# Attention pairs of blocks: two-block rounds, a third round in flight, and a new memory layout

## The diff under test

The attention's blocks are pipelined in rounds of two. In round g TensorE makes the scores of both blocks of group g, the heads of group g-3, the identity products of group g-2, and one third of the next pair's transposes of q and k. There are six buffers of logits, four PSUM banks of scores (bank 7 among them) and one bank of heads. VectorE, ScalarE and GpSimd follow in the same rounds. The memory of the attention is laid out anew, so that the units behind the first six can be loaded piece by piece before the attention is over: the first when all q and k are transposed, the second when the logits of block 41 are done, the third in two halves. The six early units follow each other without a gap, and the zeros are written later, by one transfer that waits for the first fetched rows; GpSimd waits for it ahead of its loop over the tiles.

```diff
@@ -34,6 +34,10 @@
     NPAIR = B * PAIRS
     UPB = PAIRS * QB
     HALF = QB // 2
+    GROUPS = B * (H // 2) * QB // 2
+    GPP = QB // 2
+    NB = 6
+    LAG = 2
     GLOB = 32
     WIN = 2 * P
...
@@ -147,20 +151,27 @@
         raw_qk = [[view(QB, P) for _ in range(2)] for _ in range(2)]
         v_own, v_win, qT, kT = [[None, None] for _ in range(4)]
-        v_own[0], v_win[0], qT[0], kT[0] = view(2, QB, HD), view(2, QB - 2, HD), view(S), view(QB, WIN)
-        bias8 = view(H, BCOLS)
-        assert GENERAL_AT <= top[0] - 2 * BCOLS
-        prob = [view(2, WIN) for _ in range(4)]
+        bias_low = view(H - 2, BCOLS)
+        qT[0], kT[0], v_own[0], v_win[0] = view(S), view(QB, WIN), view(2, QB, HD), view(2, QB - 2, HD)
+        assert top[0] >= EARLY_HALF * UNIT // 2
+        general_from = top[0]
+        prob = [view(2, WIN) for _ in range(NB)]
         probT = [view(2, 2, P) for _ in range(2)]
-        general_end = top[0]
-        v_win[1], v_own[1], qT[1], kT[1] = view(2, QB - 2, HD), view(2, QB, HD), view(S), view(QB, WIN)
+        v_win[1] = view(2, QB - 2, HD)
+        bias_high = view(2, BCOLS)
+        general_end = X_AT - QB * WIN - S - 2 * QB * HD
+        top[0] = general_end
+        v_own[1], qT[1], kT[1] = view(2, QB, HD), view(S), view(QB, WIN)
...
@@ -365,7 +376,7 @@
         def halves(n):
-            return 2 if n > 2 * E + RING2 else 1
+            return 2 if n > 2 * E + RING2 or n == EARLY + 2 else 1
         def loaded(n):
@@ -377,7 +388,7 @@
         def score_bank(u, h):
-            return bank[1 + (2 * u + h) % 3]
+            return (bank[1], bank[2], bank[3], bank[7])[2 * (u % 2) + h]
...
@@ -468,7 +478,10 @@
                 to, of = weights(units[n]), W[layer, which][e].rearrange("(c p) f -> p c f", p=P)
                 chunks = to.shape[1] // halves(n)
                 for h in range(halves(n)):
-                    if h:
+                    if h and n == EARLY + 2:
+                        sp.wait_ge(heads_ready, UPB * B)
...
@@ -479,8 +492,7 @@
             load_v(0)
             load_v(1)
-            UNIT_AFTER = [p for p in range(-1, NPAIR - 2) if p != PAIRS - 1]
-            assert len(UNIT_AFTER) == EARLY
+            UNIT_AFTER = range(-1, EARLY - 1)
             for p in range(-1, NPAIR - 2):
                 if p + 3 < NPAIR:
@@ -492,13 +504,6 @@
                     load_v(p + 2)
                 if p in UNIT_AFTER:
                     load_unit(UNIT_AFTER.index(p))
-                if p in ZERO_AFTER:
-                    sp.wait_ge(zeros_made, 1)
-                    part = ZERO_AFTER.index(p)
-                    first, end = [TT * n // len(ZERO_AFTER) for n in (part, part + 1)]
-                    sp.dma_start(out.rearrange("(n p) d -> p n d", p=P)[:, first:end, :],
-                                 zero_row[:].unsqueeze(1).to_broadcast([P, end - first, DM])).then_inc(rows_zeroed, 16)
                 if p < 0:
...
@@ -516,15 +520,21 @@
             sums_before = {down3: 1, up4: 3}
             for n in order:
                 m = before_unit(n)
+                if n == EARLY + 1:
+                    sp.wait_ge(logits_ready, 2 * (UPB * B - QB))
                 if n == EARLY + 2:
-                    sp.wait_ge(heads_ready, UPB * B)
+                    sp.wait_ge(heads_ready, UPB * B - QB)
                 if n == EARLY + DURING:
                     sp.wait_ge(part_ready, 1)
                 if n == up3:
-                    sp.wait_ge(c4_ready, 1)
+                    sp.wait_ge(first_arrived[FIRST - 1], 16)
+                    sp.wait_ge(zeros_made, 1)
+                    sp.dma_start(out[0:N].rearrange("(n p) d -> p n d", p=P),
+                                 zero_row[:].unsqueeze(1).to_broadcast([P, TT, DM])).then_inc(rows_zeroed, 16)
                 if n in sums_before:
...
-                    g.tensor_tensor(prob[u % 4][:, :, off:], prob[u % 4][:, :, off:],
-                                    row_inv[:, u % 4, :].unsqueeze(2).to_broadcast([P, 2, WIN - off]), ALU.mult).then_inc(probs_ready, 1)
-                    if 2 <= i <= 3:
-                        v_window(p, i - 2)
-                    if 1 <= i <= 2 and p + 1 < NPAIR:
-                        window((p + 1) % 2, i - 1, 3 * (p + 1) + 2)
+                    own = prob[u % NB][:, :, off:]
+                    g.tensor_tensor(own, own, row_inv[:, u % NB, :].unsqueeze(2).to_broadcast([P, 2, WIN - off]),
+                                    ALU.mult).then_inc(probs_ready, 1)
+                    if i == 1:
+                        for part in range(2):
+                            v_window(p, part)
+                    if i == 3 and p + 1 < NPAIR:
+                        for part in range(2):
+                            window((p + 1) % 2, part, 3 * (p + 1) + 2)
...
@@ -699,7 +712,6 @@
             pool.wait_ge(tiles_ready, 1)
             pairs = loop_pairs(pool)
             pool.wait_ge(tables_ready, 1)
-            pool.wait_ge(rows_zeroed, 16 * len(ZERO_AFTER))
             def tile(i, k, j=None):
@@ -732,6 +744,7 @@
                               c_fetched[k][:, 0:SLOTS].unsqueeze(1).to_broadcast([P, NG, SLOTS])).then_inc(c4_ready, 1)
             fetch(0, 0)
+            pool.wait_ge(rows_zeroed, 16)
             with g.Fori(0, pairs) as j:
                 for k in range(2):
                     tile(2 * j + k, k, j)
...
                             copy(x_sb[:, bass.ds(QB * b + i, 1), bass.ds(2 * P * pp2 + s * P, P)], bank[6][:, 0:P]).then_inc(all_heads_stored, 1)
                 act.wait_ge(all_heads_stored, UPB * B + 1)
-                copy(credit[:, 4:5], credit[:, 0:1]).then_inc(out_bank_free, HALVES * B)
+                copy(credit[:, 4:5], credit[:, 0:1]).then_inc(out_bank_free, GROUPS)
             with nc.scalar.Else():
                 for j in range(3):
                     store_qk(0, j, j, bank[FIRST_BANKS[j]])
-                for u in range(UPB * B + 5):
-                    p, i = divmod(u, QB)
-                    if u < UPB * B:
-                        off = P if i == 0 else 0
-                        for h in range(2):
-                            act.wait_ge(logits_ready, 2 * u + h + 1)
-                            own = prob[u % 4][:, h, off:]
...
-                    w = u - 5
-                    if w >= 0 and w % HALF == HALF - 1:
-                        store_heads(w // HALF, w + 1)
+                for g in range(GROUPS + LAG + 1):
+                    p, gi = divmod(g, GPP)
+                    if g < GROUPS:
+                        for u in (2 * g, 2 * g + 1):
+                            off = P if u % QB == 0 else 0
+                            for h in range(2):
+                                act.wait_ge(logits_ready, 2 * u + h + 1)
+                                own = prob[u % NB][:, h, off:]
+                                last = nc.scalar.activation(own, own, ACT.Exp, bias=neg_max[:, u % 2, h:h + 1], scale=-1.0,
+                                                            accum_out=row_sum[:, u % NB, h, 0:1])
+                            last.then_inc(exps_ready, 1)
+                    if g >= LAG + 1:
+                        store_heads(g - LAG - 1)
+                    if p + 1 < NPAIR:
+                        store_qk((p + 1) % 2, gi, 3 * (p + 1) + gi)
...
-                        dve.wait_ge(sums_ready, w + 1)
-                        vec.reciprocal(row_inv[:, w % 4, :], row_total[:, w % 4, :]).then_inc(inv_ready, 1)
-                    if p < PAIRS - 1 and i in (2, 4):
-                        make_bias(2 * (p + 1) + i // 2 - 1)
+                    pp = p % PAIRS
+                    dve.wait_ge(scores_ready, u + 1)
+                    if u >= NB:
+                        dve.wait_ge(probT_ready, u - NB + 1)
+                    if i == 0:
+                        dve.wait_ge(bias_made, 2 * (pp + 1))
+                    vec.memset(credit[:, 8 + u % 2:9 + u % 2], 0.0)
+                    n0, nb = bias_cols(i)
+                    off = WIN - nb
+                    for h in range(2):
+                        vec.tensor_tensor_reduce(
+                            out=prob[u % NB][:, h, off:], in0=score_bank(u, h)[:, off:WIN],
+                            in1=bias_of(2 * pp + h)[:, n0:n0 + nb], scale=-SCALE, scalar=3.0e38,
+                            op0=ALU.add, op1=ALU.min, accum_out=neg_max[:, u % 2, h:h + 1]).then_inc(logits_ready, 1)
+                def total(u):
+                    dve.wait_ge(exps_ready, u + 1)
+                    vec.tensor_reduce(row_total[:, u % NB, :], row_sum[:, u % NB], AX.X, ALU.add).then_inc(sums_ready, 1)
+                def inverse(u):
+                    dve.wait_ge(sums_ready, u + 1)
+                    vec.reciprocal(row_inv[:, u % NB, :], row_total[:, u % NB, :]).then_inc(inv_ready, 1)
+                def store_probs(u):
+                    dve.wait_ge(probT_ready, u + 1)
+                    if u >= 2:
+                        dve.wait_ge(heads_ready, u - 1)
```

(136 more changed lines are left out.)

25 lines of the change are left out of this document (7 added, 18 removed).

## What the kernel has to compute

```python
batch, n_heads, seq, head_dim = (2, 8, 768, 64); n_global, n_local = (8, 96)
# attention
is_global = pos[None, :] < n_global
is_local = (rel >= 0) & (rel < n_local)          # rel = query - key
scores = scale * q @ k.T - slopes * dist; scores = where(keep, scores, -1e9)
a = exp(scores - max); a = a / (sum(a) + 1e-09); x = a @ v
...
# soft mixture: x (1536, 512), w1 (8, 512, 1024), w2 (8, 1024, 512), 4 slots an expert
logits = x @ phi; d = softmax(logits, 0); slot_input = d.T @ x
slot_out[e] = relu(slot_input[e] @ w1[e]) @ w2[e]
x = softmax(logits, 1) @ slot_out
...
# top-2 mixture with a noisy gate
noisy_logits = x @ w_gate + log1p(exp(x @ w_noise)) * noise
out[mask] += top2_w * (relu(x[mask] @ w1[e]) @ w2[e])     # each token goes to two experts
```

## Baseline

| what | value |
|---|---|
| time, median of 3 runs | 390.84 us (389.11 to 394.97) |
| the profiled execution | 389.11 us, span 387.4 us, mean granted TensorE clock 0.974 |
| TensorE busy | 362.8 us (94%) |
| VectorE busy | 183.7 us (47%) |
| ScalarE busy | 170.6 us (44%) |
| GpSimd busy | 214.8 us (55%) |
| bytes moved by DMA | 88.87 MB, mean 229 GB/s |

### Profiler output for the unedited kernel

One profiled execution on the slowest core, in us unless ns is written; L12 is line 12 of the kernel. 1 busy time (PEld: TensorE's weight loads), 2 busy tenths in 40 slices (PEclk: granted clock), 3 DMA queues, 4 the chain that ended last, 5 costly groups with the idle time before them and its releaser, 6 DMA issues.

```text
span 387.4 us, 8683 instructions
## 1 busy us (share of the span) xinstructions
PE 362.8 (94%) x2904; PEld 252.7 (65%) x2904; DVE 183.7 (47%) x640; ACT 170.6 (44%) x429; POOL 214.8 (55%) x422
## 2 busy tenths in 40 slices
PE   6899999999997999888899999999999999999990
PEld 6466666666663443556678777777777777777770
DVE  2788877777753011286362634425425326254210
ACT  2667777777441100151452635425436236253310
POOL 3677876666801050013267755867656778766741
PEclk9899999999999999799899999999999999999996
DMA  8979999999799999998777888977758763332542
GB/s 160 235 213 323 238 255 306 235 338 319 294 399 359 384 400 387 398 407 303 243 229 180 237 248 246 253 162 183 229 141 248 173 143 47 49 41 32 57 45 39
DMA packets 71994, 88.87 MB, mean 229 GB/s; under 512 B 41633, under 2 KB 42129, under 8 KB 71953
## 3 DMA queue, kind: packets, MB, share of 16 engines
q1 hardware_dynamic: 66464, 79.84, 63.1%
q0 software_dynamic: 5200, 8.49, 15.5%
q10 hardware_dynamic: 288, 0.00, 0.0%
HBM read 77.33 MB, written 10.99 MB: 228 GB/s over the span
## 4 chain that ended last, share of the span: by engine, by line
PE 31%; issue 29%; POOL 17%; DVE 13%; DMA 7%; POOLq 1%; DVEq 1%; ACT 1%; ACTq 0%
PE y_bank L1594 10%; DMA weight_ring<-in_moe_w 5%; PE y_bank L1597 5%; POOL c_fetched L689 5%; POOL turn_mark L561 4%; DVE arena L1046 4%; PE h_banks L1461 4%; POOL out_rows L719 3%; PE y_bank L1498 3%; DVE row_inv L1068 2%; PE h_banks L1583 2%; PE bank L1529 1%; PE bank L1276 1%; PE h_banks L1276 1%; DMA counts_i<-in_n_local 1%
## 5 line engine op out<-in xcount | busy, mean ns | idle before, releaser
L1594 PE MATMUL y_bank<-w_hi,hT_hi 128*128 128x512 f32 x224 | 91.2, 407 | 0.5 <-ACT hT_hi L880 0.5
L1228 DVE SCALAR_TENSOR_TENSOR hT_lo<-h_banks,hT_hi 128x512 fp32r<-128x512 f32 x56 | 38.5, 689 | 111.0 <-ACT hT_hi L880 111.0
L1594 PE MATMUL y_bank<-w_lo,hT_hi 128*128 128x512 f32 x224 | 88.2, 394 | 0.0
L880 ACT ACTIVATE hT_hi<-h_banks 128x512 fp32r<-128x512 f32 x56 | 33.4, 597 | 100.2 <-PE y_bank L1597 53.2
L624 POOL TENSOR_TENSOR arena<-arena,row_inv 128x512 f32<-128x512 f32 (+1 forms) x48 | 49.6, 1033 | 27.0 <-DVE row_inv L1068 26.4
L561 POOL TENSOR_TENSOR turn_mark<-turn_mark 128x1 f32<-128x1 f32 x135 | 43.9, 329 | 37.2 <-DMA out_rows<-arena,add_row 19.8
L1597 PE MATMUL y_bank<-w_hi,hT_lo 128*128 128x512 f32 x224 | 60.4, 392 | 0.0
L796 ACT ACTIVATE arena<-arena,neg_max 128x256 f32<-128x256 f32 (+1 forms) x96 | 46.3, 483 | 24.8 <-DVE neg_max L1046 24.2
L719 POOL DMA_INDIRECT out_rows<-arena,add_row x28 | 45.0, 1608 | 14.2 <-issue 13.6
L1594 PEld LDWEIGHTS y_bank<-w_hi,hT_hi 128*128 128x128 f32 x224 | 43.9, 196 | 10.8 <-issue 2.7
L1597 PEld LDWEIGHTS y_bank<-w_hi,hT_lo 128*128 128x128 f32 x224 | 42.5, 190 | 9.1
(11 more groups left out here) (197 smaller groups left out, 487.8 us busy)
## 6 DMA issues: line engine op xcount, KB each, us to landing
weight_ring<-in_moe_w SPq DMA_DIRECT2D x15, 2048.0 KB, 12.0
weight_ring<-in_moe_w SPq DMA_DIRECT2D x24, 1024.0 KB, 6.1
arena<-in_moe_w SPq DMA_DIRECT2D x5, 2048.0 KB, 12.3
arena<-in_q SPq DMA_DIRECT2D x16, 192.0 KB, 6.7
arena<-in_k SPq DMA_DIRECT2D x16, 192.0 KB, 5.4
arena<-in_v SPq DMA_DIRECT2D x8, 384.0 KB, 4.1
out_rows<-zero_row SPq DMA_DIRECT2D x2, 1536.0 KB, 10.5
out_rows<-arena,add_row POOLq DMA_INDIRECT x28, 5.0
```

Source lines behind the costliest of these rows:

```text
L1228: vec.scalar_tensor_tensor(hidden_of(hT_lo, half), h_banks[half][:, :, 0:FR], 0.0, hidden_of(hT_hi, half), ALU.max, ALU.subtract).then_inc ...
L1594: mm(y_of(i), hT_hi[:, n, :], w[e % 2][:, n, :], start=(n == 0 and w is w_hi), stop=False)
```

## On the chip

The kernel now needs 4.3% more time.

The changed kernel takes 408.6 us in the median (404.72 to 413.58, 12 runs), the kernel before 393.38 us (389.11 to 397.76, 12 runs). The ratio is 1.0427, 95% interval 1.0376 to 1.0479: slower by 4.3%. Some executions of either kernel fall into a second, slower state; the medians take in all executions, the ratios only the others. The profiled execution has a span of 405.0 us against 387.4 us, 17.6 us more, and a mean granted clock of 0.959 against 0.974.

What follows compares the result with a forecast made beforehand. TensorE was taken to bound the attention up to about 104 us, the weights after it. 390.8 us, less 8 (4 attention, 4 backlog), plus 2 for zeros, gave about 385, put at 384.5 us, range 377 to 392.

Steps and rivals of the forecast that it cites:

- 4 us off by the new rounds: Attention: small stalls inside TensorE's pieces go, 4.8 us over 48 blocks, less about 1 us for fill and drain.
- 4 us by a shorter backlog of weights: Weight transfers after the attention: a backlog of about 4 us at the soft mixture's product can go before the second layer.
- 2 us back for the zeros: Zeros sent among the weights just ahead of the first added rows: GpSimd waits for them, costing 2 us.
- strongest way to the other side: Zeros hold up first row additions and the ring by some 10 us, attention gains nothing: about 397 us; no separate chance.
- likeliest case: Whole kernel: 8 us off where the second layer begins, 2 us back for the zeros, put at 384.5 us.
- besides what the attention gives: Start of the second layer: the attention's 4 us gain comes off there in addition to the backlog, 8 us together.
- 0.1 us a block off 1.93 us: Attention: stalls inside TensorE's pieces shrink by 0.1 us of each block's 1.93 us, 48 times, 4.8 us.
- about 1 us was taken off for fill and drain together: Attention's start and end: the deeper pipeline's fill and drain cost about 1 us of the 4.8 us gain.

## Afterwards

### Why the prediction was wrong

The prediction was 384.5 us with a range of 377 to 392 us; the kernel took 408.6 us. The sum was: 4 us off by the new rounds, 4 us by a shorter backlog of weights, 2 us back for the zeros. None of the three came out, and the last one decided.

**The main cause: the zeros, sent late, ahead of the first row additions.** Of the 17.6 us by which the profiled execution is longer, 10.1 us arise in the tiles, behind the second layer's first product. GpSimd may add no rows before the output is zeroed. In the changed kernel it waits 11.7 us for the 3 MB, and since the same engine also fetches the rows of the tiles to come, TensorE then waits 8.7 us for fetched rows in the tiles (0.4 us before) and runs some of them at the lower clock (window mean of 0.83 from 220 to 240 us, before 1.00). With the old attention and only the late zeros and their neighbours in the queue put in, the kernel took 404.57 us, a ratio of 1.0387 (1.0299 to 1.0475). With the new attention and the transfers put back as they were, it took 392.62 us, a ratio of 1.0026 (0.9983 to 1.007). With only the zeros moved, into a gap where the queue waits anyway, the changed kernel took 400.77 us; its tiles were 7.4 us shorter, TensorE waited 3.1 us for fetched rows, and the clock from 220 to 240 us was 1.00. The other 7.46 us of the 17.6 are there already when the second layer starts, and come from the attention (below), for the most part from q and k that land late. So the loss is one of the transfers: the new rounds with the old transfers are within 1% of the kernel before.

**The step that failed in size: 2 us for the zeros.** The prediction saw that the zeros stood just ahead of the first added rows, and named as its strongest way to the other side that they hold up the additions by some 10 us and end at 397 us. Its likeliest case took only 2 us, as if GpSimd had slack for nearly all of the wait. The cost came out near the 10 us of the other side: moving the zeros away made the changed kernel's tiles 7.4 us shorter, and in the old kernel the late zeros, with their neighbours in the queue, made them 13.4 us longer. GpSimd did have slack at this place. Before, it waited 7.7 us there for ScalarE; the 11.7 us for the zeros take the place of that wait and go 4.0 us beyond it. But GpSimd does the fetches and the additions in one order of program, so the wait for the one stops the other, and it came at the start of the tiles, where no fetches are made ahead beyond the first few. How 4.0 us for GpSimd become 7.4 us and more of the tiles was not taken apart; TensorE's waits for fetched rows and its lower clock behind them are a part.

**The step that failed in kind: the backlog of 4 us.** The prediction counted the weights back from the second layer's start to the product of the soft mixture for which the transfers wait, and thought that loading more before the attention's end would start the second layer sooner. From that product to the second layer's first it was 52.08 us before, and 52.15 us after. What the ring had in store at that point bought nothing; the extra room showed as a stretch of 10 us, from 121 us on, in which the transfers fell to 130 GB/s. The part "besides what the attention gives" was sound: the start of the second layer follows the end of the attention one to one, here by 7.4 us the wrong way.

**The rounds: right in the middle, wrong at both ends.** The prediction took 0.1 us a block off 1.93 us. Where nothing holds it up, a pair takes 10.04 us, 1.67 us a block: the mechanism, shorter pieces of TensorE's work when two blocks stand together, is right and is worth 0.26 us. It was multiplied by all 48 blocks, though. In the changed kernel one pair of eight, the fifth, ran at that pace; with the early units behind q and k, three did. In sum the soft mixture started 7.39 us late:

- In the first three pairs VectorE sets the pace as far as the traces tell: it is busy 8.3 to 9.3 of every 10 us from 10 to 50 us, before 7.4 to 8.7. There each round ends with making a bias, just when GpSimd runs its products; that operation takes 1.28 us and once 2.94 us, instead of the 0.81 us of the kernel before. The changed kernel's fourth pair starts 2.55 us late. With the biases made earlier in the round (and the zeros and units moved in both kernels) the fourth pair started 5.7 us sooner than without that last edit, and the soft mixture 4.8 us sooner than in the kernel before.
- In the seventh pair TensorE stands still for 3.2 us for the k of the next one, and runs at the lower clock behind that. Transposes of q and k now fill all three rounds of a pair, so their memory becomes free at the end of a pair and is needed again at the end of the first round of the pair after next. In the changed kernel this was from 68.8 to 82.8 us, 14.0 us, and 12.6 us where TensorE did not wait; before, it was from 63.8 to 81.9 us, 18.1 us. With a 2 MB unit sent just ahead of q and k, they were late for two of the pairs. With the unit sent behind them, the waits for k fell from 6.7 to 2.4 us (the 2.4 us at the attention's start), and the second layer started 7.3 us sooner, in line with the kernel before. (How late the attention ends varies: with the same attention code and order, and only the zeros moved behind it, the soft mixture started 3.2 us sooner, so that the order is worth 4 to 7 us.) The time of the whole kernel did not show it (406.71 us), since the late zeros still held the tiles. With the transfers as they were, some units still stood ahead of q and k and there was no such wait, so the order is one cure and not the only one.
- The deeper drain costs 1.85 us; about 1 us was taken off for fill and drain together.

The Trainium skill, "DMA: Bandwidth & Descriptors", section "Queues, rings and completion order", states that on each DMA engine the descriptors of a ring are consumed in the order of the ring. That agrees with the fall from 6.7 to 2.4 us when the same bytes were issued the other way round.

**What remains open.** Why the tiles lost 16.2 us with the late zeros when the attention ended early, and 10.1 us when it ended late, is not settled; nor is how much of the 13.4 us in the old kernel is due to the neighbours of the zeros. With the zeros early and the units behind q and k, the tiles still took 4.1 us more than before. There, row additions take 6.1 us to land between 195 and 285 us, against 5.5 us before, and the third unit of the second layer is released sooner than before; no run changed that release alone. With the biases made sooner as well, and the same release, the tiles took only 1.1 us more than before and the additions 5.0 us, so the release by itself does not explain the 4.1 us. All these lengths are from one execution of each kernel.

### What to carry to other kernels

A transfer that leaves a busy stage has to go somewhere, and the price is set by who waits for it in the new place: look for the engine that must wait, and for what else that engine does in program order. When a pipeline is regrouped, work out anew for every buffer how long it is between "free" and "needed", and compare that with the time to land behind whatever stands ahead in the same queue. And a gain inside a stage is only worth the rounds that it reaches: take the first and the last ones from their own rows.

### What the runs showed of the hardware

A VectorE operation with two operands in SBUF and GpSimd's work hold each other up. In the changed kernel (VectorE and GpSimd, 17 to 21 us) the making of a bias, 0.81 us where it starts first (at 14.19 us), starts during GpSimd's products and ends only after GpSimd has gone through them and the copies behind them:

```profile
17.08 2.03 POOL L635 TENSOR_TENSOR arena<-arena,row_inv 128x512 f32<-128x512 f32 x2
...
17.76 2.94 DVE L961 SCALAR_TENSOR_TENSOR arena<-arena 128x640 f32<-128x640 f32 x1
19.06 0.28 POOL L603 COPY arena<-arena 128x128 f32<-128x128 f32 x1
19.29 0.29 POOL L604 COPY arena<-arena 128x128 f32<-128x128 f32 x1
19.53 0.50 POOL L607 COPY arena<-arena 128x384 f32<-128x384 f32 x1
```

GpSimd is done at 20.03 us, VectorE at 20.70 us. That VectorE stood still for all five of GpSimd's instructions is read from these ends alone. Where it is VectorE that comes first, GpSimd pays: in the kernel before, a product that takes 1.04 us at 29.61 us takes 1.54 us when it starts 0.16 us after the bias.

```profile
27.47 0.80 DVE L948 SCALAR_TENSOR_TENSOR arena<-arena 128x640 f32<-128x640 f32 x1
27.63 1.54 POOL L624 TENSOR_TENSOR arena<-arena,row_inv 128x512 f32<-128x512 f32 x1 [1.62 <-DVE row_inv L1068]
```

The Trainium skill, "SBUF — State Buffer", section "Who interferes with whom", states it so: "A DVE instruction with two SBUF inputs contends with a GpSimd instruction that reads SBUF". Both traces agree. The page also says that the order of issue decides who is blocked, which is what the two fences show.
